# One buffer of split expert weights, refreshed in place, and a loop of one expert instead of two

### What does this kernel compute?

```python
# x: (2304, 512) from the attention
expert_idx = np.argmax(x @ w_gate, axis=1)
for e in range(8):
    xe = x[expert_idx == e]
    h = np.maximum(xe @ w1[e], 0.0)      # w1[e]: 512 x 1024
    out[expert_idx == e] = gate_w[...] * (h @ w2[e])   # w2[e]: 1024 x 512
return ((out @ w_a) * (out @ w_b)) @ w_out   # d_ff = 1536
```

### What does the change do?

One pair of buffers holds the split weights of all experts. In the last window of an expert the weights of the next are split into it, unit by unit, once TensorE has read what lies there for the last time: w1 in four units of rows as before (two in the last steps of the first product, two behind it), w2 in four units of 128 output columns, one behind each step of the second product. TensorE then waits for one unit of w2 at each column step. The loop runs over single experts, with one copy of the code for either size. On ScalarE and VectorE a window with splits (now the last of an expert, before it was the first) and one without have separate code, as before. The second pair of buffers is first written in tile 0.

```diff
+def unit_of(weights, d):
+    if d < 4:
+        return weights[:, 2 * d:2 * d + 2, :]
+    return weights[:, 8:16, (d - 4) * P:(d - 3) * P]
...
-            with eng.Fori(0, E // 2) as j:
-                for b in range(2):
-                    e = j * 2 + b
-                    packed = load(eng, T_PACKED, e, 0, E * WMAX * 8 ** len(SIZES))
-                    c0 = packed // 8 ** len(SIZES)
-                    ns = [packed // 8 ** k % 8 for k in reversed(range(len(SIZES)))]
+            with eng.Fori(0, E) as e:
+                packed = load(eng, T_PACKED, e, 0, E * WMAX * 8 ** len(SIZES))
+                c0 = packed // 8 ** len(SIZES)
+                ns = [packed // 8 ** k % 8 for k in reversed(range(len(SIZES)))]
+                if peeled:
+                    c1 = load(eng, T_LAST, e, 0, E * WMAX)
+                for n, nt in zip(ns, SIZES):
                     if peeled:
-                        for n, nt in zip(ns, SIZES):
-                            with eng.If(n > 0):
-                                window(e, b, 0, c0, nt, True)
-                    for n, nt in zip(ns, SIZES):
-                        first = 1 if peeled else 0
-                        with eng.If(n > first):
-                            with eng.Fori(first, n) as i:
-                                window(e, b, i, c0 + i, nt, False)
+                        with eng.If(n > 1):
+                            with eng.Fori(0, n - 1) as i:
+                                window(e, i + 1, c0 + i, nt, False)
+                        with eng.If(n > 0):
+                            window(e, n, c1, nt, True)
+                    else:
+                        with eng.If(n > 0):
+                            with eng.Fori(0, n) as i:
+                                window(e, i + 1, c0 + i, nt, False)
...
                     for d in range(KD):
+                        pe.wait_ge(s_wlo2, 4 * e + d + 1)
...
-                                if f % 2 == 0:
-                                    pe.wait_ge(s_wlo2, 4 * e + f // 2 + 1)
...
-                        if splitting:
-                            split_hi(e + 1, f, 1 - b)
+                        if last and f in (5, 6):
+                            split_hi(e + 1, f - 5, 0)
                     x_hi(c + 1, (0, 1))
+                    if last:
+                        split_hi(e + 1, 2, 0)
+                        split_hi(e + 1, 3, 0)
...
+                        if last and d < KD - 1:
+                            split_hi(e + 1, 4 + d, 0)
                     act.wait_ge(s_yc, c * KD + KD)
                     act.dma_start(yT[:, :, bass.ds(row, nt)], y[:, :, 0:nt]).then_inc(s_st, 16)
+                    if last:
+                        split_hi(e + 1, 7, 0)
...
-                        if splitting and 1 <= f <= 4:
-                            split_lo(e + 1, f - 1, 1 - b)
-                    x_lo(c + 1)
+                        if last and f in (6, 7):
+                            split_lo(e + 1, f - 6, 0)
+                    x_lo(c + 1, (0, 1))
+                    if last:
+                        split_lo(e + 1, 2, 0)
+                        split_lo(e + 1, 3, 0)
+                    x_lo(c + 1, (2, 3))
...
-                with pool.Fori(0, E // 2) as j:
-                    for b in range(2):
-                        e = j * 2 + b
-                        split_lo(e + 1, 1 - b)
+                with pool.Fori(0, E) as e:
+                    split_lo(e + 1, 0)
```

More of the change, by code:

```diff
@@ L64 @@
 WORK = 11600
-T_WINDOWS, T_BEFORE, T_NEEDED, T_PACKED = 0, 1, 2, 3
+T_WINDOWS, T_BEFORE, T_NEEDED, T_PACKED, T_LAST = 0, 1, 2, 3, 4
 C_ID, C_TRI, C_SCORE = 0, 128, 256
@@ L648, in split_hi @@
                     act.wait_ge(s_raw1 if d < 4 else s_raw2, 16)
-                    nc.scalar.copy(w_hi[:, 2 * d:2 * d + 2, :], w_raw[:, 2 * d:2 * d + 2, :]).then_inc(s_whi, 1)
+                    nc.scalar.copy(unit_of(w_hi, d), unit_of(w_raw, d)).then_inc(s_whi, 1)
                 split_hi(0)
@@ L744, in _ @@
                     nc.vector.tensor_copy(table[:, row, :], numbers)
-                step(nc.vector.tensor_copy(window_at[:, :], begins[:, :, :].rearrange("p e w -> p (e w)")))
+                nc.vector.tensor_scalar(table[:, T_LAST, :], wins[:, 1, :], -1.0, None, ALU.add)
+                step(nc.vector.tensor_copy(window_at[:, 1:], begins[:, :, :].rearrange("p e w -> p (e w)")))
                 for d in range(8):
                     dve.wait_ge(s_whi, d + 1)
-                    nc.vector.tensor_tensor(w_lo[:, 2 * d:2 * d + 2, :], w_raw[:, 2 * d:2 * d + 2, :],
-                                            w_hi[:, 2 * d:2 * d + 2, :].bitcast(F32), ALU.subtract
-                                            ).then_inc(s_wlo1 if d < 4 else s_wlo2, 1)
+                    nc.vector.tensor_tensor(unit_of(w_lo, d), unit_of(w_raw, d), unit_of(w_hi, d).bitcast(F32),
+                                            ALU.subtract).then_inc(s_wlo1 if d < 4 else s_wlo2, 1)
             @block.gpsimd
@@ L847, in windows, with first_row @@
         def windows(eng, window, peeled):
-            with eng.Fori(0, E // 2) as j:
-                for b in range(2):
-                    e = j * 2 + b
-                    packed = load(eng, T_PACKED, e, 0, E * WMAX * 8 ** len(SIZES))
-                    c0 = packed // 8 ** len(SIZES)
-                    ns = [packed // 8 ** k % 8 for k in reversed(range(len(SIZES)))]
-                    if peeled:
-                        for n, nt in zip(ns, SIZES):
-                            with eng.If(n > 0):
-                                window(e, b, 0, c0, nt, True)
-                    for n, nt in zip(ns, SIZES):
-                        first = 1 if peeled else 0
-                        with eng.If(n > first):
-                            with eng.Fori(first, n) as i:
-                                window(e, b, i, c0 + i, nt, False)
+            with eng.Fori(0, E) as e:
[5 more added lines that the diff above has]
+                for n, nt in zip(ns, SIZES):
+                    if peeled:
+                        with eng.If(n > 1):
[7 more added lines that the diff above has]
+                                window(e, i + 1, c0 + i, nt, False)
         def windows_in_all(eng):
             return load(eng, T_WINDOWS, E - 1, 1, WMAX) + load(eng, T_BEFORE, E - 1, E - 1, E * WMAX)
-        def first_row(eng, e, i):
-            return eng.value_load(window_at[0:1, bass.ds(e * WMAX + i, 1)], min_val=0, max_val=N)
+        def first_row(eng, e, nth):
+            return eng.value_load(window_at[0:1, bass.ds(e * WMAX + nth, 1)], min_val=0, max_val=N)
         def tiles(eng, tile):
@@ L896, in load_rows @@
                 def load_rows(e, i, c):
-                    row = first_row(sp, e, i)
+                    row = first_row(sp, e, i + 1)
                     sp.wait_ge(s_xT, c * KD)
@@ L951, in transposes, with window @@
                         last.then_inc(s_xT, 1)
-                def window(e, b, i, c, nt, splitting):
-                    w1h, w1l, w2h, w2l = (x[b][:, half:half + 8, :] for half in (0, 8) for x in (w_hi, w_lo))
+                def window(e, i, c, nt, last):
+                    w1h, w1l, w2h, w2l = (x[0][:, half:half + 8, :] for half in (0, 8) for x in (w_hi, w_lo))
                     pe.wait_ge(s_xl, c * KD + KD)
@@ L999, in ready @@
                     s, d = E + block // 16, block % 16 // 2
-                    pe.wait_ge(s_wlo1 if d < 4 else s_wlo2, 4 * s + d % 4 + 1)
+                    if s == E and d >= 4:
+                        pe.wait_ge(s_wlo2, 4 * s + 4)
+                    else:
+                        pe.wait_ge(s_wlo1 if d < 4 else s_wlo2, 4 * s + d % 4 + 1)
                 def down(n, f):
@@ L1036, in split_hi @@
                     act.wait_ge(s_raw1 if d < 4 else s_raw2, stage * 16 + 16)
-                    out = w_hi[b] if b < 2 else w_hi3
-                    nc.scalar.copy(out[:, 2 * d:2 * d + 2, :], w_raw[:, 2 * d:2 * d + 2, :]).then_inc(s_whi, 1)
+                    if b == 0:
+                        nc.scalar.copy(unit_of(w_hi[0], d), unit_of(w_raw, d)).then_inc(s_whi, 1)
+                    else:
+                        out = w_hi[1] if b == 1 else w_hi3
+                        nc.scalar.copy(out[:, 2 * d:2 * d + 2, :], w_raw[:, 2 * d:2 * d + 2, :]).then_inc(s_whi, 1)
                 def x_hi(c, ks):
@@ L1096, in split_lo, with x_lo @@
                     wh, wl = (w_hi[b], w_lo[b]) if b < 2 else (w_hi3, w_lo3)
+                    assert d < 4
                     nc.vector.tensor_tensor(wl[:, 2 * d:2 * d + 2, :], w_raw[:, 2 * d:2 * d + 2, :],
                                             wh[:, 2 * d:2 * d + 2, :].bitcast(F32), ALU.subtract).then_inc(s_wlo1, 1)
-                def x_lo(c):
-                    for k in range(KD):
+                def x_lo(c, ks):
+                    for k in ks:
                         dve.wait_ge(s_xh, c * KD + k + 1)
@@ L1146, in tile @@
```

(23 more changed lines are left out.)

### What does the profiler show before the change?

One profiled execution on the slowest core, in us unless ns is written; L12 is line 12 of the kernel. 1 busy time (PEld: TensorE's weight loads), 2 busy tenths in 40 slices (PEclk: granted clock), 3 DMA queues, 4 the chain that ended last, 5 costly groups with the idle time before them and its releaser, 6 DMA issues.

```text
span 1143.2 us, 17670 instructions
## 1 busy us (share of the span) xinstructions
PE 1011.1 (88%) x6404; PEld 857.9 (75%) x6405; DVE 468.9 (41%) x987; ACT 412.2 (36%) x734; POOL 183.7 (16%) x120
## 2 busy tenths in 40 slices
PE   6999999999911989668986699999999999999997
PEld 3555555555500989668986699999999999999996
DVE  6888888888570313312332144221222212212211
ACT  4666666666520424423443245211111112111111
POOL 1212121212043303203331233010010010100101
PEclk9999999999965999889988899999999999999999
DMA  3121212225026434235433352000000000000000
GB/s 142 50 87 62 85 62 85 64 83 209 15 99 253 121 152 169 100 120 199 175 127 116 140 185 80 28 29 1 28 28 5 23 28 28 28 0 0 28 1 28
DMA packets 24749, 93.22 MB, mean 82 GB/s; under 512 B 4221, under 2 KB 12029, under 8 KB 21978
## 3 DMA queue, kind: packets, MB, share of 16 engines
q1 hardware_dynamic: 15306, 55.60, 14.4%
q0 software_dynamic: 4320, 30.45, 7.1%
q10 hardware_dynamic: 5040, 6.06, 1.6%
HBM read 76.65 MB, written 15.45 MB: 81 GB/s over the span
## 4 chain that ended last, share of the span: by engine, by line
PE 62%; issue 6%; POOL 1%; DMA 1%; DVE 1%; ACT 0%; POOLq 0%; DVEq 0%; SPq 0%
PE bank L888 16%; PE bank L889 16%; PE bank L890 16%; PE bank L1012 4%; PE bank L1014 4%; PE bank L1013 4%; POOL ordered_rows L758 1%; PE bank L949 1%; DMA rows<-ordered_rows 1%; DMA ordered_rows<-work,pos_int 0%; POOL out L1197 0%; DVE logits L672 0%; DVE out_sb L1126 0%; DVE x_lo L1103 0%; ACT x_hi L1043 0%
## 5 line engine op out<-in xcount | busy, mean ns | idle before, releaser
L889 PE MATMUL bank<-tile_y_lo,weights_hi 128*128 128x384 f32 x576 | 194.2, 337 | 0.0
L890 PE MATMUL bank<-tile_y_hi,weights_lo 128*128 128x384 f32 x576 | 193.8, 336 | 0.0
L888 PE MATMUL bank<-tile_y_hi,weights_hi 128*128 128x384 f32 x576 | 193.8, 336 | 0.0
L1133 DVE TENSOR_TENSOR ab<-bank,a_sb 128x384 f32<-128x384 f32 x72 | 40.2, 558 | 304.2 <-ACT a_sb L1070 295.8
L1070 ACT COPY a_sb<-bank 128x384 f32<-128x384 f32 x72 | 34.5, 479 | 314.8 <-PE bank L890 314.8
L888 PE MATMUL bank<-x_hi,weights_hi 128*128 128x270 f32 (+1 forms) x288 | 93.0, 323 | 56.4 <-issue 55.2
L405 ACT ACTIVATE exp<-scores,negmax_tau 128x576 f32<-128x576 f32 x144 | 103.1, 741 | 81.3 <-DVE negmax_tau L472 81.1
L1168 POOL TENSOR_TENSOR weights_lo<-weights_raw,weights_hi 128x1024 fp32r<-128x1024 f32 x36 | 88.9, 2500 | 253.0 <-ACT weights_hi L1038 253.0
L249 PE MATMUL scores<-qk 64*128 64x288 f32 (+1 forms) x640 | 101.8, 451 | 17.0 <-DVE probs L494 9.9
L472 DVE TENSOR_REDUCE negmax_tau<-scores 128x1 f32<-128x576 f32 x144 | 104.7, 755 | 28.1 <-PE scores L249 26.1
L1110 DVE SCALAR_TENSOR_TENSOR h_lo<-bank,h_hi 128x270 fp32r<-128x270 f32 (+1 forms) x72 | 32.9, 456 | 193.4 <-ACT h_hi L1048 193.4
(11 more groups left out here) (147 smaller groups left out, 1668.5 us busy)
## 6 DMA issues: line engine op xcount, KB each, us to landing
weights_raw<-in_w POOLq DMA_DIRECT2D x10, 2048.0 KB, 9.9
weights_raw<-in_w SPq DMA_DIRECT2D x10, 2048.0 KB, 7.6
qk<-in_qk SPq DMA_DIRECT2D x15, 1008.0 KB, 4.9
rows<-ordered_rows SPq DMA_DIRECT2D x9, 684.0 KB
values<-in_vg SPq DMA_DIRECT2D x16, 360.0 KB, 2.9
tile_y<-ordered_yT SPq DMA_DIRECT2D x6, 768.0 KB, 4.8
ordered_yT<-y ACTq DMA_DIRECT2D x7, 540.0 KB, 5.4
ordered_yT<-y ACTq DMA_DIRECT2D x2, 684.0 KB, 4.8
```

The costliest lines, as they stand in the source:

```text
L888: nc.tensor.matmul(out, wh, ah, start=first, stop=False)
L889: nc.tensor.matmul(out, wh, al, start=False, stop=False)
L890: return nc.tensor.matmul(out, wl, ah, start=False, stop=last)
L1133: nc.vector.tensor_tensor(g[f % 2][:, :], b_ps[f % 2], a_sb[f % 2][:, :], ALU.mult).then_inc(s_g, 1)
```

### How fast was the old version?

| | us |
|---|---|
| time, median of 3 (lowest, highest) | 1144.69 (1144.41, 1148.37) |
| time of the profiled execution | 1144.94 |
| its span | 1143.2 |
| TensorE busy | 1011.1 |
| TensorE load of weights busy | 857.9 |
| VectorE, ScalarE, GpSimd busy | 468.9, 412.2, 183.7 |
| TensorE idle before the first matmul of an expert, "issue", 7 gaps | 55.2 |
| the longest of them | 11.4 |

### What was expected?

It took TensorE to bound the experts' stretch; 14 us less at the passages plus 6 to 7 us of low clock made about 21 us, so 1124 us, 8 times in 10 between 1102 and 1158.

### What happened to the run time?

Run time went down by 4.6%.

The changed kernel took 1092.82 us (median of 4, 1091.37 to 1093.96) against 1144.55 us for the kernel before on the same chip (1143.02 to 1148.37): 51.7 us less, ratio 0.9543, 95% interval 0.9516 to 0.9569. The span of the profiled execution is 1091.4 us, before it was 1143.2.

What follows compares the result with a forecast made beforehand.

Steps and rivals of the forecast that it cites:

- the gaps at the passages: TensorE's stops from one expert to the next, about 366 to 680 us: seven, no releaser shown, 55.2 us in all.
- the gaps are loads of code after a jump: At TensorE's passages between experts: the seven gaps, 55.2 us, were read as code being loaded after a far jump.
- the first three passages: TensorE's expert loop: each a skip and a turn back costing about 11 us, so 33 us against 24.3 before.
- until expert 3 had run the code in one piece: TensorE's expert loop: once expert 3 runs through the second copy from the first, the whole loop stays at hand.
- the last four passages fall to about 2 us each: TensorE's expert loop, kept at hand after expert 3: these passages fall from 30.9 us to about 2 each, 22.9 less.
- each removed gap gives back about 1.6 us of low clock: TensorE after each gap: matmuls start 0.23 us apart instead of 0.125; four such starts less give 6 to 7 us.
- the splits in place fit under the column steps: Expert windows: split units of 1 and 2.5 us hide under column steps of 3 us.
- all code is kept: Alternative case for the expert loop: all code is kept from its first pass on, some 40 us go; no chance given.

### Why was the prediction wrong?

The main cause of the measured outcome is that TensorE's loop over the experts no longer has its code loaded again. With one code copy for each window size and expert parity back on TensorE alone, and everything else as changed, the kernel took 1142.3 us, against 1092.8 changed and 1144.6 before. Between 432 and 630 us TensorE's instruction queue had 24 packets before and none after, and the gaps at the passages went from 55.2 to 6.2 us.

- **That the gaps are loads of code after a jump:** right. In the kernel before each had packets on the instruction queue beside it, and in every run gaps of over 1 us at the passages came only with such packets.
- **That the first three passages would cost about 11 us each, a skip and a turn back, 33 us in all:** this is the step that failed. They stopped TensorE for 4.72, 0.17 and 0.57 us, 27.5 us less than the 33, and 0.8 us more of waiting for VectorE followed the second. The prediction took the price of a far jump from before and held it to be due until expert 3 had run the code in one piece. By itself a far jump had no such price. The kernel before, with every jump and all four copies kept but its code moved by 12.9 KB, had 5.0 us of such gaps; moved by 6 KB it had 51.4. What decides is whether the loop's code stays loaded, and its place in the program changes that. Counted in blocks of 16 KB from the start of TensorE's compiled program, the loop of 109.5 KB wasn't kept over eight blocks and was over seven; the changed loop of 54.6 KB touches four. This count is an inference with a flaw: moved by 12.9 KB, the loop over tiles touches eight blocks by it, one of them with 0.3 KB, and was kept. The 4.72 us are code arriving for the first time: two packets came at that gap, and none from 432 to 630 us.
- **That the last four passages fall to about 2 us each:** right in direction and too high. Those gaps with no releaser are at most 0.6 us each, and a wait of 0.7 us for VectorE follows in three of the windows.
- **That each removed gap gives back about 1.6 us of low clock:** right as a size. Six gaps went instead of four, and 9.4 us came instead of 6 to 7.
- **That the splits in place fit under the column steps:** nearly. With TensorE's loop back over two experts, its only new wait was one of 2.8 us at the first tile. New in the changed kernel are 2.9 us of waiting for VectorE in the first windows of four experts, behind ScalarE (its last split of w2 now stands between its store and the next window; that this split is the reason was not tried by itself), and the same 2.8 us at the first tile, whose load of y is issued behind a load of raw weights that waits for the later splits of w1.
- **What the prediction didn't see:** ScalarE's loop, halved by the same change, is a condition of the full gain. With ScalarE's loop alone over two experts the kernel took 1113.7 us: its loop of about 26 KB was loaded again pass after pass (29 packets on ScalarE's instruction queue against 13), ScalarE stood up to 6.9 us, and TensorE waited 15.4 us behind it. In the kernel before, TensorE was late itself at the same passages and hid this.

The 40 us that the prediction gave to "all code is kept" was the right case, priced 12 us low: 49.0 us of gaps and 9.4 us of clock, less 5.7 us of new waits.

The Trainium skill, "Runtime: NRT & Kernel Launch", Instruction fetch mechanics, gives 16 KiB blocks and an instruction memory of 128 KiB for TensorE, 32 KiB for most engines. The traces agree with the block on TensorE (0.87 MB in 53 packets), not on ScalarE (0.25 MB in 30 packets, 8 KB each). Seven blocks kept and eight not is what 128 KiB would give if one block is always loaded ahead; that condition is an inference, not measured by itself. The same section holds that only two blocks are at hand and that a jump out of them waits for a fetch. These runs contradict that: the changed loop of 54.6 KB took far jumps for 200 us without one packet on TensorE's queue.

### What carries over to other kernels?

Where an engine has "issue" gaps at the turns of a long loop, count the loop's code and look at the packets on the instruction queues in those gaps: packets in every pass mean that the loop isn't kept, and its size and its place in the 16 KB blocks are worth changing, even by code that is jumped over. Do it for every engine in the loop, since the next one's loads show only once the first no longer waits: here ScalarE's were worth some 20 us (1113.7 against 1092.8 us) and had been invisible. And price a gap on TensorE with the low clock behind it, here 1.6 us on top of each.

### What did the runs show of the hardware that was not expected?

- The same 109.5 KB loop cost 55 us of gaps or 6 us, by its place alone: shifted by 12.9 KB of skipped code the kernel took 1108.45 us against 1145.55 us, with 27 packets against 53.
- The loop over tiles (101 KB) had no packets in its second pass in the kernel before, where it touches seven blocks, counted from the start of TensorE's compiled program. In the changed kernel the same code lies over eight, and it is loaded again. Moved by 12.9 KB it lies over eight too, but with 0.3 KB in the first, and had no packets in its second pass. The rows of the changed kernel from 862 to 1010 us, the q8 queue and then TensorE's busy time:

```profile
q8 instruction: 6, 0.10, 0.3%
```

```profile
862.00:1010.00 148.00, 148.00 (x778) 138.95 (x778) 31.73 (x53) 25.94 (x49) 6.74 (x12) 1.00 0.05 17
```

  There it cost nothing: TensorE was busy all 148 us. Here code that was run through in order was loaded in time; it was the experts' passages, which skip and turn back, that waited. Why this loop's own turn back costs no more than 0.3 us while the experts' cost 5.27 us was not tried.
- With 206 semaphore increments ahead of its loop TensorE began 65.7 us after its last work, with 96 of them 49.1 us, with none 42.6 us, when its rows had come. The 110 increments between the first two took 16.6 us, 0.15 us each; at that price 206 take 31 us and would have fitted. What the rest of the delay is was not looked for.
- For ScalarE the packets are 8 KB; a loop of about 26 KB was loaded again pass after pass, one of 13.1 KB wasn't. Its limit between the two was not looked for.
